# Decayed linear attention with paired heads: a compact state whose product runs as eight 64x64 products, and w_in loads moved by one unit

**Profile.** How to read it: one execution, slowest core, us unless ns; L and a number is a source line. 1 busy time by engine, 2 the same in 40 slices (tenths; PEclk the granted TensorE clock), 3 DMA queues, 4 the chain that set the end, 5 groups by cost and what they waited for, 6 DMA issues and landing times.

```text
span 582.3 us, 9129 instructions
## 1 busy us (share of the span) xinstructions
PE 574.0 (99%) x3335; PEld 491.9 (84%) x3335; DVE 358.1 (61%) x550; ACT 365.2 (63%) x643; POOL 260.9 (45%) x219
## 2 busy tenths in 40 slices
PE   7999999999999999999999999999999999999997
PEld 6898788888898999989999788888888888888886
DVE  5777655544757567887576767655555445555544
ACT  3556332533545455565555888888787877787874
POOL 0044895674000000000001677787676776676773
PEclk9999999999999999999999999999999999999999
DMA  9998486655898898567572920000100000100002
GB/s 187 224 227 181 123 337 253 245 217 237 313 323 320 339 306 303 200 217 255 188 252 75 373 97 1 2 0 1 72 1 0 1 0 0 72 1 1 1 0 73
DMA packets 70696, 87.59 MB, mean 150 GB/s; under 512 B 42112, under 2 KB 58752, under 8 KB 67584
## 3 DMA queue, kind: packets, MB, share of 16 engines
q1 hardware_dynamic: 58032, 83.92, 43.2%
q10 hardware_dynamic: 12624, 3.15, 2.8%
HBM read 62.42 MB, written 24.64 MB: 150 GB/s over the span
## 4 chain that ended last, share of the span: by engine, by line
PE 96%; DVE 1%; ACT 1%; DMA 1%; issue 0%; SPq 0%; DVEq 0%
PE bank L1232 22%; PE bank L1119 15%; PE bank L1120 15%; PE bank L1121 15%; PE bank L1165 14%; PE bank L1142 7%; PE bank L1106 2%; PE bank L1072 2%; PE bank L1061 2%; PE bank L1098 1%; PE bank L1086 1%; DMA raw_q<-in_q 1%; PE bank L1251 1%; DVE wsum L712 0%; DVE x_lo L697 0%; DVE probs L682 0%
## 5 line engine op out<-in xcount | busy, mean ns | idle before, releaser
L1023 POOL TENSOR_TENSOR upper<-upper,hsq 128x512 f32<-128x512 f32 x48 | 62.2, 1297 | 217.4 <-ACT upper L610 217.4
L1119 PE MATMUL bank<-x_hi,w_in 128*128 128x512 f32 (+1 forms) x384 | 150.3, 391 | 1.1 <-DVE x_lo L697 0.6
L1120 PE MATMUL bank<-x_lo,w_in 128*128 128x512 f32 (+1 forms) x384 | 149.8, 390 | 0.0
L1121 PE MATMUL bank<-x_hi,w_in 128*128 128x512 f32 (+1 forms) x384 | 149.4, 389 | 0.0
L1232 PE MATMUL bank<-w_out,g_hi 128*128 128x512 f32 x376 | 115.8, 389 | 0.0
L887 DVE SCALAR_TENSOR_TENSOR bank<-bank,guess 128x512 f32<-128x512 f32 (+1 forms) x48 | 33.0, 688 | 96.7 <-ACT guess L627 96.7
L1119 PEld LDWEIGHTS bank<-x_hi,w_in 128*128 128x128 f32 x384 | 72.2, 188 | 16.5 <-issue 1.1
L1121 PEld LDWEIGHTS bank<-x_hi,w_in 128*128 128x128 f32 x384 | 72.1, 188 | 15.2
L1120 PEld LDWEIGHTS bank<-x_lo,w_in 128*128 128x128 f32 x384 | 72.2, 188 | 13.6
L1232 PEld LDWEIGHTS bank<-w_out,g_hi 128*128 128x128 f32 x376 | 70.5, 188 | 14.7
L1035 POOL TENSOR_TENSOR g_lo<-g,g_hi 128x512 fp32r<-128x512 f32 x47 | 63.4, 1348 | 27.8 <-ACT g_hi L573 27.8
(11 more groups left out here) (115 smaller groups left out, 917.8 us busy)
## 6 DMA issues: line engine op xcount, KB each, us to landing
wc_even<-kept_combinations SPq DMA_DIRECT2D x8, 1792.0 KB, 7.3
wc_odd<-kept_combinations SPq DMA_DIRECT2D x8, 1792.0 KB, 7.3
staged<-in_moe_w_in SPq DMA_DIRECT2D x32, 256.0 KB, 3.7
staged<-in_moe_w_out SPq DMA_DIRECT2D x32, 256.0 KB, 4.2
kept_combinations<-wc_even SPq DMA_DIRECT2D x4, 1792.0 KB, 5.9
kept_combinations<-wc_odd SPq DMA_DIRECT2D x4, 1792.0 KB, 6.1
kept_w<-w_out SPq DMA_DIRECT2D x13, 512.0 KB, 4.4
w_out<-kept_w SPq DMA_DIRECT2D x13, 512.0 KB, 5.6
```

The lines of the kernel that those rows point to most:

```text
L1023: pool.tensor_tensor(upper[:, f % 2, :], upper[:, f % 2, :], hsq[:, :], ALU.mult).then_inc(p_half, 1)
L1119: nc.tensor.matmul(ps, hi, xh, start=kc == 0, stop=False)
L1120: nc.tensor.matmul(ps, hi, xl, start=False, stop=False)
L1121: last = nc.tensor.matmul(ps, lo, xh, start=False, stop=kc == KC - 1)
```

**Timings so far.**

| What | Before |
|---|---|
| Device time, median of 3 runs | 584.68 us (584.41 to 585.06) |
| The profiled execution, its own time | 584.09 us |
| Its span | 582.3 us |
| TensorE matmul busy | 574.0 us (99%) |
| VectorE busy | 358.1 us (61%) |
| ScalarE busy | 365.2 us (63%) |
| GpSimd busy | 260.9 us (45%) |
| Granted TensorE clock | full speed in all 40 slices |
| Chain that ended last: TensorE | 96% |
| State times queries (line 1098), share of that chain | 2% |

**Computes.**

```
# q, k, v: [2 batches, 8 heads, 768 tokens, 64]; gamma[h] = 1 - 2**(-5-h)
for t in range(768):
    state = gamma * state + k[t] (outer) v[t]        # [2, 8, 64, 64]
    y[t]  = (q[t] @ state) / 8
x = y as [1536 tokens, 512]                          # heads side by side
h = x @ w_in;  g = max(h, 0) + alpha * min(h, 0);  x = g @ w_out          # 512 -> 2048 -> 512
h = x @ w2_in; g = P(h) / (Q(|h|) + 1e-6);         out = g @ w2_out       # rational activation
```

**Change tried.** Heads p and p+4 make a pair instead of 2p and 2p+1; the scaled queries and keys are written in that order. `state` holds 4 x 64 columns per batch instead of 4 x 128 with zeros, so that it isn't cleared, and one copy of 128x256 fills it in place of two of 64x256. Both batches' key-value sums lie in one bank, so `key_values` waits for the copy of the unit just before. The product of state and queries is eight products of 64x64 by 128 columns, each on one quarter of the TensorE array, in place of four of 128x128 by 128. The output of a unit lies in two banks, one for heads 0 to 3, one for 4 to 7, and `x_hi` and `x_lo` of it are made in two halves of 256 columns each. The second product of the first layer takes bank 1 in place of bank 6. Each of the pieces 0 to 3 and 5 of w_in is loaded one place later in the DMA queue.

```diff
-        qT_ps, kT_ps, s_even_ps, s_odd_ps, kv_even_ps, y_ps, kv_odd_ps = banks[:7]
-        kv_ps = (kv_even_ps, kv_odd_ps)
+        qT_ps, kT_ps, s_even_ps, s_odd_ps, both_kv_ps = banks[:5]
+        y_ps = (banks[5], banks[6])
+        kv_ps = tuple(both_kv_ps[:, i * PAIRS * D:(i + 1) * PAIRS * D] for i in range(B))
...
-            return banks[6 if n % 2 and n < NF + 2 else 7]
+            return banks[1 if n == 1 else 6 if n % 2 and n < NF + 2 else 7]
...
                 if u == UNITS - 1:
+                    load_split(3)
                     load_split(4)
-                    load_split(5)
                 load_v(u - 1)
-                if 6 <= u < 10:
-                    load_split(u - 6)
+                if 7 <= u < 10:
+                    load_split(u - 7)
                 elif u == 10:
                     load_raw(0)
+            load_split(5)
             load_split(6)
...
             def y_hi(u, r, col):
                 act.wait_ge(y_done, u + 1)
-                nc.scalar.activation(x_hi[:, :, bass.ds(col, P)],
-                                     y_ps[:, :].rearrange("p (k t) -> p k t", k=KC),
-                                     ACT.Copy).then_inc(x_hi_ready, 1)
+                for j in range(2):
+                    nc.scalar.activation(x_hi[:, 2 * j:2 * j + 2, bass.ds(col, P)],
+                                         y_ps[j][:, 0:2 * P].rearrange("p (k t) -> p k t", t=P), ACT.Copy
+                                         ).then_inc((x_half_ready, x_hi_ready)[j], 1)
...
-                for j in range(2):
-                    rows = slice(j * D, (j + 1) * D)
-                    last = nc.scalar.activation(
-                        state[rows, r, :].rearrange("p (k e) -> p k e", e=P)[:, :, rows],
-                        kv_ps[r][rows, 0:PAIRS * D].rearrange("p (k e) -> p k e", e=D), ACT.Copy)
-                last.then_inc(state_copied, 1)
+                nc.scalar.activation(state[:, r, :], kv_ps[r], ACT.Copy).then_inc(state_copied, 1)
...
-            nc.vector.memset(state[:, :, :], 0.0).then_inc(state_zeroed, 1)
...
             def key_values(u, r):
-                first = isinstance(u, int) and u < 2
-                if not first:
-                    pe.wait_ge(state_copied, u - 1)
+                if u > 0:
+                    pe.wait_ge(state_copied, u)
...
+            def y_tile(p, j):
+                return y_ps[j][p % 2 * D:(p % 2 + 1) * D, p // 2 * P:(p // 2 + 1) * P]
...
                     for p in range(PAIRS):
-                        cols = slice(p * P, (p + 1) * P)
-                        last = nc.tensor.matmul(y_ps[:, cols], state[:, r, cols], qT[:, r, cols],
-                                                start=p == 0, stop=False, skip_group_check=True)
+                        for j in range(2):
+                            rows = slice(j * D, (j + 1) * D)
+                            last = nc.tensor.matmul(y_tile(p, j), state[rows, r, p * D:(p + 1) * D],
+                                                    qT[rows, r, p * P:(p + 1) * P],
+                                                    start=p < 2, stop=False, skip_group_check=True)
                     last.then_inc(inter_done, 1)
...
-                for p in range(PAIRS):
-                    cols = slice(p * P, (p + 1) * P)
-                    for j in range(2):
+                for j in range(2):
+                    for p in range(PAIRS):
                         last = nc.tensor.matmul(
-                            y_ps[j * D:(j + 1) * D, cols], vt[:, u % 3, p * P + j * D:p * P + (j + 1) * D],
+                            y_tile(p, j), vt[:, u % 3, head(p, j)],
...
-                elif n == NF:
+                if n == 3:
                     pe.wait_ge(x_lo_ready, UNITS)
```

More of the change, by code:

```diff
@@ L80, in build @@
             probs = ab("probs", [P, 2, H * P])
-            state = ab("state", [P, 2, DM])
+            state = ab("state", [P, 2, PAIRS * D])
             token_decay = ab("token_decay", [P, 2 * H])
@@ L146, in table @@
         def table(c, half):
-            return table_ps[:, bass.ds(c * 2 * H + half * H, H)].unsqueeze(2).to_broadcast([P, H, D])
+            return table_ps[:, bass.ds(c * 2 * H + half * H, H)].rearrange("t (j p) -> t j p", j=2).unsqueeze(3).to_broadcast([P, 2, PAIRS, D])
         def token_half(half):
@@ L216, in build @@
         kv_done = sem("kv_done")
-        state_zeroed = sem("state_zeroed")
         state_copied = sem("state_copied")
@@ L220, in build @@
         y_done = sem("y_done")
+        x_half_ready = sem("x_half_ready")
         x_hi_ready = sem("x_hi_ready")
@@ L426, in y_hi @@
                 act.wait_ge(y_done, u + 1)
-                nc.scalar.activation(x_hi[:, :, bass.ds(col, P)],
-                                     y_ps[:, :].rearrange("p (k t) -> p k t", k=KC),
-                                     ACT.Copy).then_inc(x_hi_ready, 1)
+                for j in range(2):
+                    nc.scalar.activation(x_hi[:, 2 * j:2 * j + 2, bass.ds(col, P)],
+                                         y_ps[j][:, 0:2 * P].rearrange("p (k t) -> p k t", t=P), ACT.Copy
+                                         ).then_inc((x_half_ready, x_hi_ready)[j], 1)
             def copy_state(u, r):
                 act.wait_ge(kv_done, u + 1)
-                if isinstance(u, int) and u < 2:
-                    act.wait_ge(state_zeroed, 1)
-                else:
+                if u >= 2:
                     act.wait_ge(inter_done, u - 1)
-                for j in range(2):
-                    rows = slice(j * D, (j + 1) * D)
-                    last = nc.scalar.activation(
-                        state[rows, r, :].rearrange("p (k e) -> p k e", e=P)[:, :, rows],
-                        kv_ps[r][rows, 0:PAIRS * D].rearrange("p (k e) -> p k e", e=D), ACT.Copy)
-                last.then_inc(state_copied, 1)
+                nc.scalar.activation(state[:, r, :], kv_ps[r], ACT.Copy).then_inc(state_copied, 1)
             def w_raw_hi(p):
@@ L674, in scale @@
                     nc.vector.tensor_tensor(
-                        dst[:, r, :].rearrange("p (h d) -> p h d", d=D),
-                        src[:, r, :].rearrange("p (h d) -> p h d", d=D), table(c, half), ALU.mult
+                        dst[:, r, :].rearrange("t (p j d) -> t j p d", j=2, d=D),
+                        src[:, r, :].rearrange("t (j p d) -> t j p d", j=2, d=D), table(c, half), ALU.mult
                     ).then_inc(scaled, 1)
@@ L695, in y_lo @@
             def y_lo(u, col):
[L696 to L700, removed]
+                for j in range(2):
+                    dve.wait_ge((x_half_ready, x_hi_ready)[j], u + 1)
+                    chunk = (slice(None), slice(2 * j, 2 * j + 2), bass.ds(col, P))
+                    last = nc.vector.tensor_tensor(x_lo[chunk],
+                                                   y_ps[j][:, 0:2 * P].rearrange("p (k t) -> p k t", t=P),
+                                                   x_hi[chunk].bitcast(F32), ALU.subtract)
+                last.then_inc(x_lo_ready, 1)
             def scale_again(u, c, r):
@@ L1084, in key_values, with head @@
                     for j in range(2):
-                        head = slice(p * P + j * D, p * P + (j + 1) * D)
                         last = nc.tensor.matmul(
-                            kv_ps[r][j * D:(j + 1) * D, p * D:(p + 1) * D], ks[:, r, head],
-                            vt[:, u % 3, head], start=first and p == 0, stop=True, skip_group_check=True)
+                            kv_ps[r][j * D:(j + 1) * D, p * D:(p + 1) * D],
+                            ks[:, r, p * P + j * D:p * P + (j + 1) * D], vt[:, u % 3, head(p, j)],
+                            start=u == 0 and p == 0, stop=True, skip_group_check=True)
                 last.then_inc(kv_done, 1)
+            def head(p, j):
+                return slice((PAIRS * j + p) * D, (PAIRS * j + p + 1) * D)
+            def y_tile(p, j):
+                return y_ps[j][p % 2 * D:(p % 2 + 1) * D, p // 2 * P:(p // 2 + 1) * P]
             def outputs(u, r):
-                first = isinstance(u, int) and u < 2
+                first = u < 2
                 if not first:
@@ L1102, in outputs @@
                 pe.wait_ge(v_loaded[u % 3], 16 * (u // 3) + 16)
-                for p in range(PAIRS):
-                    cols = slice(p * P, (p + 1) * P)
-                    for j in range(2):
+                for j in range(2):
+                    for p in range(PAIRS):
                         last = nc.tensor.matmul(
-                            y_ps[j * D:(j + 1) * D, cols], vt[:, u % 3, p * P + j * D:p * P + (j + 1) * D],
+                            y_tile(p, j), vt[:, u % 3, head(p, j)],
                             probs[:, r, (j * PAIRS + p) * P:(j * PAIRS + p + 1) * P],
-                            start=first and p == 0, stop=True, skip_group_check=True)
+                            start=first and p < 2, stop=True, skip_group_check=True)
```

**After the run.** New time over old: 1.0017, so close to no change.

The changed kernel took 585.67 us (median of 22 runs, 584.43 to 587.86), the kernel before 584.48 us in the runs beside it: a ratio of 1.0017, 95% interval 1.0009 to 1.0025. It became slower by about a sixth of a per cent.

What follows compares the result with a forecast made beforehand. TensorE, running its blocks back to back, was taken to bound the attention units between 16 and 53 us. Nine units times 0.37 us gave 3.3 us, less 0.6 us for costs, hence 582.0 us, range 580.5 to 585.3.

Steps and rivals of the forecast that it cites:

- the size of the new state product: State product in each attention unit: 16 quarter-array products take 0.57 to 0.65 us in place of 0.99, gaining 0.35 to 0.4.
- The feared case: State product: quarters overlap no better than halves, 0.92 us plus about 0.2 for shape changes, 585.9 us; chance of slower 0.14.
- the sum for attention: Attention units 2 to 9 and 11: nine times 0.37 us, 3.3 us won, with 0.6 us taken off.
- such things: Attention units: 0.6 us off for an extra array shape change, costlier x_lo halves on VectorE and late q and k loads.
- so TensorE stays the bound and the gain is kept: Attention units: masked scores end 0.53 us before the block needing them, so TensorE still bounds and 0.35 to 0.4 us stays won.
- the later w_in pieces only make room: DMA queue: loading w_in pieces later only makes room for other loads; no size given.

**Why the prediction was wrong: a gain in attention that ran into the preparation of weights.**

The prediction was 582.0 us (580.5 to 585.3) and faster; the kernel took 585.67 us, against 584.48 before, and became 0.17% slower.

**The main cause.** The gain in attention was won, and lost again in a wait for weights. Between 60 and 85 us TensorE is followed closely by another chain: pieces of w_in, numbered as they are loaded, are split on GpSimd, which then makes the low parts of weight combinations, whose end releases the next load of w_out, of which VectorE makes sums in front of the activation that frees TensorE's bank. It did not bound the kernel before, but had only about 1.55 us of slack. The change brought TensorE there 2.59 us earlier and, by the later w_in pieces, the chain 1.7 us later. The result is, in the profiled execution, one wait of 2.6 us of TensorE for that activation, followed by a stretch in which the granted clock averaged 0.72 over 6 us; the wait and what followed it cost about 4.5 us and outweighed the 2.59 us won. With the whole change kept, and the chain shortened by letting GpSimd make the first combination while it idled for a piece and by loading the next part of w_out earlier, the wait shrank to 0.6 us, the clock stayed full and the kernel took 582.35 us beside 584.28 (ratio 0.9971, 0.996 to 0.9983).

**Right: the size of the new state product.** The prediction took eight products on quarters of the TensorE array to overlap as halves do, 0.57 to 0.65 us in place of 0.99. The block took 0.59 us, 16 records at 37 ns each, where the blocks of 128 columns on half arrays pace 58 ns. The feared case, quarters no better than halves and 585.9 us, didn't come; that its time lies near the measured 585.67 is chance. The Trainium skill, "TensorEngine Tiling (Array Packing)", section "Key Properties", says that different tiles can run their weight loads and matmuls in parallel, and that a change of tiling mode drains the engine. The trace agrees with the first by that pace. With the second it is consistent: the time from the start of the block of transposes to the start of this one grew from 0.93 to 1.03 us (39.60 to 40.63 after).

**About right: the sum for attention.** The gain per unit was put at 0.35 to 0.4 us; with that extra 0.1 us a unit went from 4.50 to 4.20 us, 0.30. Late keys around 51 us (VectorE idled 1.17 us for them) cost some tenths too. The prediction had taken 0.6 us off 3.3 for such things, which leaves 2.7; the first layer was reached 2.17 us earlier, its second products 2.59.

**Wrong: the step "so TensorE stays the bound and the gain is kept".** It was argued from the attention units alone, where the masked scores end 0.53 us before the block that needs them; whether TensorE stays the bound behind attention was not asked. TensorE's 99% of busy time doesn't answer that: it says who was last, not how far behind the next one was. The slack could be read from the kernel before: the activation done at 73.03, TensorE busy until about 74.6. The attention change without the new order gained nothing that could be measured, 584.0 us beside 584.36 (ratio 0.9996, 0.9987 to 1.0005): waits of 0.7 and 0.8 us at the second and third set of weight sums, which by the starts of the blocks around them cost 2.1 us, took most of the 2.64 us won.

**Wrong: "the later w_in pieces only make room".** They made the preparation later: piece 7 was split from 62.03 in place of 60.39. With the old order put back into the changed kernel it was split from 60.05, the wait of 2.6 us shrank to 0.7, and the time went from 585.67 to 584.0: the new order is what turned no gain into a loss. Put alone into the kernel before, the new order cost 1.2 us (585.57 beside 584.36, ratio 1.0022, 1.0012 to 1.0033), by another way than in the changed kernel: a piece was split on GpSimd while VectorE made its first weight sums, which took 3.8 us in place of 2.6 and delayed the last part of attention's output, for which TensorE waited 1.8 us in place of 0.6. That the two parts together lose about what the order alone loses is therefore no simple sum; in the changed kernel these sums take 2.0 us, the wait at that place is 0.4, and the loss is the wait at the second set.

**Fallen on the way: the place of the wait.** Moving VectorE's second set of sums behind the next activation, in the changed kernel, removed the wait at 72 us and made one of 3.8 us that ended at 87 us, 586.85 us in all. GpSimd, not VectorE's order, held the chain up.

**Still open.** How much of the 1.2 us median loss is the wait and how much the clock. The profiled execution splits as 2.6 and 1.9 against 2.59 won, so that the wait alone would about undo the gain. But of the 22 executions of the changed kernel only 12 show a mean granted clock of 0.994 to 0.997, as the profiled one does (0.997); the other 10 show 0.999 or 1.0 and still took 585.2 us in the median (the 12 took 585.9). So some 0.7 us are lost without a low stretch of that size, and no trace of such an execution was kept to say where. And the gain of 1.9 us with the shorter chain was measured with one such chain; the kernel before, given the same edit, lost 2.4 us by a collision of VectorE and GpSimd that the changed kernel doesn't have, and so is no clean control.

**What to carry to other kernels.**

Before counting on a gain on the busiest engine, read for each wait just behind the change how long its releaser had been done: until the side chain is shortened too, the gain can be no more than that slack. A prefetch that looks early may be the head of a long serial chain; moving it later by one place moves everything behind it. When a wait is removed and the time doesn't fall, look for it at the next use of the same chain, and shorten the chain where its slowest engine idles.

**What the runs showed of the hardware that was not expected.**

VectorE's additions and subtractions of two SBUF operands took longer when GpSimd worked beside them: a 128x512 one 0.68 us with GpSimd idle and up to 1.82 us with it busy, a 128x256 one 0.41 and up to 1.52. The Trainium skill, "SBUF — State Buffer", section "SBUF: two separate sides", gives the rule: a VectorE operation with two SBUF inputs and a GpSimd operation that reads SBUF take a shared pair of ports as an exclusive lock for a whole instruction. The trace agrees: the largest extra time is about 1.1 us for both sizes, and not a share of their own length. With the later pieces in the kernel before, a subtraction began at 57.64, beside a GpSimd operation from 57.53 to 58.84, and ended at 59.39, 0.55 us after GpSimd was done, where it takes 0.68 alone. Moving GpSimd's work in the kernel before lengthened its first set of sums from 2.6 us to 3.8 and 4.6 and cost 1.2 us (later pieces) and 2.4 us (the shorter chain).

In the profiled executions the granted clock fell to the 1.2 GHz level behind single waits of TensorE of 2.6, 2.8 and 3.8 us in the middle of dense work; behind one of 1.8 us it stayed at 2.4. In the changed kernel six of the next first-layer matmuls were paced at 0.43 us in place of 0.23, and about 1.6 us was lost at that clock, so that the wait of 2.6 us cost 4.5 in all.
